# A fused attention and expert kernel: the last block's logits on VectorE, two turnings in one place, shorter routing rounds

## The diff under test

- The last block's partial sums are read and added by VectorE with the same function as the other blocks' (`sum_logits`); ScalarE's copy, the 16 products on TensorE and the add behind them go.
- The search's tables are cleared by GpSimd instead of VectorE, and the table of ways is copied by ScalarE instead of VectorE.
- The first expert's first two turnings stand together, ahead of the third unit from the end; before, one stood ahead of the fifth and one ahead of the third.
- A routing round is 149 products long instead of 152: one product fewer between the second and the third count, two fewer between the sixth count and the rank.

```diff
--- before.py
+++ after.py
@@ -72,8 +72,8 @@
 DOWN_UNITS += [(N_BLK - 1, f, t) for f in range(FT) for t in range(CPB - 1)]
 DOWN_UNITS += [(N_BLK - 1, f, CPB - 1) for f in range(FT)]
 LATE_LOAD_AT = {8: (0,), 9: (1,), 10: (2,), 11: (3,), 12: (4, 5), 13: (6, 7), 14: (8, 9), 15: (10, 11)}
-LATE_TURN_AT = {len(DOWN_UNITS) - 5: 0, len(DOWN_UNITS) - 3: 1}
-END_QUAD, END_LOGITS = 3, 6
+FIRST_TURNS_AT = len(DOWN_UNITS) - 3
+END_QUAD = 3
 
 BITS = [5, 5, 6, 5, 5, 6]
 PASSES, HIGH = len(BITS), 3
@@ -91,8 +91,8 @@
 
 
 PER_UNIT = 3
-ROUND_AT, ROUND = 33, 152
-COUNT_AT, RANK_AT = [0, 17, 38, 55, 70, 87], 112
+ROUND_AT, ROUND = 33, 149
+COUNT_AT, RANK_AT = [0, 17, 37, 54, 69, 86], 109
 ROUTE = {}
 for _r in range(EXPERTS - 1):
     _at = ROUND_AT + _r * ROUND
@@ -246,6 +246,7 @@
         group, row = put("group", [P, TILES], I32), put("row", [P, TILES], I32)
         group16, row16 = put("group16", [P, TILES], BF16), put("row16", [P, TILES], BF16)
         list_f = put("list_f", [P, 2 * GROUPS])
+        summed_late = same[:, 0:BLK // BAND, :]
         put = region(C + 76 * KB, 16 * KB)
         here = put("here", [P, TILES, PLACES], BF16)
         in_group = put("in_group", [P, TILES, GROUPS], BF16)
@@ -276,7 +277,8 @@
         bank = [ctx.enter_context(nc.psum_tensor(f"bank{i}", [P, 512], F32)) for i in range(8)]
         up = bank[6:8]
         acc = bank[0:3]
-        partial_ps = bank[1]
+        n_partial = 1
+        partial_ps = bank[n_partial]
         w_og_part = bank[3]
         table_ps = bank[5:8]
         w_og_ps, bias_ps = bank[0][:, 384:384 + 4 * EXPERTS], bank[0][:, 320:320 + EXPERTS]
@@ -322,7 +324,6 @@
             at = half ^ h % 2
             return y_ps(n, h % 2)[at * HD:(at + 1) * HD, h // 2 * P:(h // 2 + 1) * P]
 
-        logit_ps = bank[2][:, 0:CPB * EXPERTS]
 
         const_in, gate_in, digits_in = sem("const_in"), sem("gate_in"), sem("digits_in")
         decays_in, upper_in, factors_in = sem("decays_in"), sem("upper_in"), sem("factors_in")
@@ -346,7 +347,7 @@
         w_og_ready, bias_totalled = sem("w_og_ready"), sem("bias_totalled")
         bias_summed, bias_ready = sem("bias_summed"), sem("bias_ready")
         quad_done, partial_copied = sem("quad_done"), sem("partial_copied")
-        logit_done, logit_copied = sem("logit_done"), sem("logit_copied")
+        logit_copied, ways_copied, search_cleared = sem("logit_copied"), sem("ways_copied"), sem("search_cleared")
         g_back_in = [sem(f"g_back_in{i}") for i in range(LOADS)]
         down_done, rows_done, x2_copied = sem("down_done"), sem("rows_done"), sem("x2_copied")
         x2_stored = [sem(f"x2_stored{i}") for i in range(OUT_STAGE)]
@@ -527,7 +528,7 @@
                         sp.wait_ge(w2_lo_done, w2_lows(q, m // 2))
                 elif i == 0:
                     sp.wait_ge(piece_lo, PIECES)
-                    sp.wait_ge(logit_done, 1)
+                    sp.wait_ge(logit_copied, N_BLK)
                 kind, t, c = w_piece(n)
                 if kind == "w1":
                     src = w1[bass.ds(e, 1), t * P:(t + 1) * P, c * HALF:(c + 1) * HALF]
@@ -678,6 +679,15 @@
 
             pool.wait_ge(up_done, STEPS)
             pool.memset(x2[:, LATE % OUT_STAGE, :], 0.0).then_inc(zeroed, 1)
+            pool.wait_ge(g_lo_done, STEPS)
+            pool.wait_ge(quad_done, QUADS * N_BLK)
+            pool.memset(over16[:, :], 0.0)
+            pool.memset(full[:, :, :], 0.0)
+            pool.memset(expert_cap[:, :], BIG)
+            pool.memset(owner[:, :], 0.0)
+            pool.memset(room[:, :], float(CAP))
+            pool.memset(left[:, :], float(CAP))
+            pool.memset(zero48[:, :], 0.0).then_inc(search_cleared, 1)
 
             def gather(p):
                 pool.wait_ge(list_ready, p + 1)
@@ -769,10 +779,10 @@
                 act.wait_ge(w_og_parted, c + 1)
                 act.activation(w_turned[:, 0, c * HALF:(c + 1) * HALF], w_og_part[:, :], ACT.Copy).then_inc(w_og_copied, 1)
 
-            def last_partial():
+            def ways_copy():
                 act.wait_ge(quad_done, QUADS * N_BLK)
-                act.wait_ge(logit_copied, N_BLK - 1)
-                act.activation(partial[:, :], partial_ps[:, :], ACT.Copy).then_inc(partial_copied, 1)
+                act.wait_ge(digits_in, 16)
+                act.activation(ways_ps, dig, ACT.Copy).then_inc(ways_copied, 1)
 
             act.wait_ge(table_done, 3)
             act.activation(q_decay[:, :, :].rearrange("p a b -> p (a b)"), table_ps[2][:, :], ACT.Copy).then_inc(q_decay_made, 1)
@@ -808,7 +818,7 @@
                     if f in ATT_AT[blk]:
                         x_copy((blk + 1) * CPB + ATT_AT[blk][f])
             g_high(STEPS - 1)
-            last_partial()
+            ways_copy()
 
             def x2_copy(tile):
                 act.wait_ge(rows_done, tile + 1)
@@ -1022,18 +1032,6 @@
                     last = pe.matmul(partial_ps[32 * j:32 * (j + 1), :], w_og[:, 4 * q + j, :], u_sb[:, (i + j) % U_RING, :],
                                      start=(q == 0), stop=True, skip_group_check=True)
                 last.then_inc(quad_done, 1)
-
-            def last_logits():
-
-                pe.wait_ge(partial_copied, N_BLK)
-                pe.wait_ge(state_added, adds(TILES))
-                pe.wait_ge(const_in, 16)
-                for c in range(CPB):
-                    for m in range(4):
-                        at = c * P + 32 * m
-                        last = pe.matmul(logit_ps[32 * m:32 * (m + 1), c * EXPERTS:(c + 1) * EXPERTS],
-                                         partial[:, at:at + 32], sel, start=True, stop=True, skip_group_check=True)
-                last.then_inc(logit_done, 1)
 
             def keep_busy(n, free):
 
@@ -1176,10 +1174,9 @@
                 if unit == END_QUAD:
                     quad(N_BLK - 1, QUADS - 2)
                     quad(N_BLK - 1, QUADS - 1)
-                if unit == END_LOGITS:
-                    last_logits()
-                if unit in LATE_TURN_AT:
-                    turn_first(LATE_TURN_AT[unit])
+                if unit == FIRST_TURNS_AT:
+                    for j in range(CT - 1):
+                        turn_first(j)
                 if tile == LATE:
                     pe.wait_ge(late_in[f // 4], 64)
                 elif t == 0:
@@ -1188,6 +1185,8 @@
                         pe.wait_ge(piece_lo, WI_PIECES + f + 1)
                 if step == 0 and OUT_BANK[t] in (6, 7):
                     pe.wait_ge(relu_done, STEPS - 7 + OUT_BANK[t])
+                if f == 0 and n_partial == OUT_BANK[tile % len(OUT_BANK)] and tile < len(OUT_BANK):
+                    pe.wait_ge(partial_copied, N_BLK)
                 if f == 0 and tile >= len(OUT_BANK):
                     pe.wait_ge(x2_copied, tile - len(OUT_BANK) + 1)
                 ts = slice(t * P, (t + 1) * P)
@@ -1321,11 +1320,6 @@
                 dve.scalar_tensor_tensor(g_sb[:, i % G_RING, 1, :], u_sb[:, i % U_RING, :], sc_b,
                                          g_sb[:, i % G_RING, 0, :].bitcast(F32), ALU.add, ALU.subtract).then_inc(g_lo_done, 1)
 
-            def last_logits():
-                dve.wait_ge(logit_done, 1)
-                dve.tensor_tensor(logit[:, (N_BLK - 1) * CPB:, :], logit_ps.rearrange("p (t e) -> p t e", e=EXPERTS),
-                                  bias_logit[:, :].unsqueeze(1).to_broadcast([P, CPB, EXPERTS]), ALU.add).then_inc(logit_copied, 1)
-
             ops = [0]
 
             def link(ins):
@@ -1342,6 +1336,7 @@
                 dve.transpose(partial[:, :], partial_ps[:, :]).then_inc(partial_copied, 1)
                 dve.wait_ge(partial_copied, blk + 1)
                 bands = [slice(i * BAND, (i + 1) * BAND) for i in range(P // BAND)]
+                summed = summed_late if blk == N_BLK - 1 else summed_early
                 part_of = partial[:, :].rearrange("p (b r) -> p b r", r=BAND)[:, :, 0:EXPERTS]
                 link(dve.tensor_tensor(summed[bands[1], :, :], part_of[bands[0], :, :],
                                        bias_logit[bands[0], :].unsqueeze(1).to_broadcast([BAND, BLK // BAND, EXPERTS]), ALU.add))
@@ -1427,19 +1422,10 @@
             g_low(STEPS - 1)
 
             dve.wait_ge(const_in, 16)
-            dve.wait_ge(g_lo_done, STEPS)
-            dve.wait_ge(quad_done, QUADS * N_BLK)
-            dve.memset(over16[:, :], 0.0)
-            dve.memset(full[:, :, :], 0.0)
-            dve.memset(expert_cap[:, :], BIG)
-            dve.memset(owner[:, :], 0.0)
-            dve.memset(room[:, :], float(CAP))
-            dve.memset(left[:, :], float(CAP))
-            link(dve.memset(zero48[:, :], 0.0))
-            dve.wait_ge(digits_in, 16)
-            link(dve.tensor_copy(ways_ps, dig))
-            last_logits()
+            sum_logits(N_BLK - 1)
             dve.wait_ge(logit_copied, N_BLK)
+            dve.wait_ge(ways_copied, 1)
+            dve.wait_ge(search_cleared, 1)
 
             def over(k_, keys, least=None):
```

(2 more changed lines are left out.)

## The computation

```python
# 1: retention attention, 4 x 8 heads of 64, 768 positions
state = gamma * state + einsum('bhd,bhe->bhde', k[t], v[t])
y[t] = scale * einsum('bhd,bhde->bhe', q[t], state)
# 2: dense layer, 512 -> 2048 -> 512
g = s * relu(x @ w_in) ** 2 + b
x = g @ w_out
# 3: eight experts, 512 -> 1024 -> 512, 384 tokens each
logits = x @ w_gate
for idx in argsort(-logits.flatten()):      # greedy, best logit first
    tok, e = idx // 8, idx % 8
    if assigned[tok] < 0 and counts[e] < 384:
        assigned[tok] = e; counts[e] += 1
out[mask_e] = relu(x[mask_e] @ w1[e]) @ w2[e]
```

## The kernel as it stood

| | before |
|---|---|
| median of 3 runs | 913.11 us |
| the profiled execution, and its span | 913.02 us, 911.1 us |
| TensorE busy | 904.3 us, 99% |
| VectorE, ScalarE, GpSimd busy | 634.6, 293.5, 238.5 us |
| chain that ended last, by engine | PE 96%, DVE 2%, DMA 1% |
| TensorE clock granted | 9 tenths or more in all 40 slices |

### One profiled run, no edit

How to read it: one execution, slowest core, us unless ns; L and a number is a source line. 1 busy time by engine, 2 the same in 40 slices (tenths; PEclk the granted TensorE clock), 3 DMA queues, 4 the chain that set the end, 5 groups by cost and what they waited for, 6 DMA issues and landing times.

```text
span 911.1 us, 18273 instructions
## 1 busy us (share of the span) xinstructions
PE 904.3 (99%) x7163; PEld 741.0 (81%) x7163; DVE 634.6 (70%) x1601; ACT 293.5 (32%) x545; POOL 238.5 (26%) x225
## 2 busy tenths in 40 slices
PE   9999999999999999999999999999999999999998
PEld 6777777778777777787787787787998998999997
DVE  6876666757666476778888888885668767867830
ACT  3553334334434454010101010101444443453521
POOL 5232322322321000001111021012454554453511
PEclk9999999999999999999999999999999999999999
DMA  9986766657755478857675768285645545555400
GB/s 338 331 325 228 253 229 237 225 216 258 262 207 210 162 258 297 291 187 249 204 247 200 254 206 253 85 254 174 227 145 176 192 162 184 176 166 180 151 35 35
DMA packets 81317, 192.91 MB, mean 212 GB/s; under 512 B 8880, under 2 KB 17584, under 8 KB 81232
## 3 DMA queue, kind: packets, MB, share of 16 engines
q1 hardware_dynamic: 77200, 178.98, 57.7%
q0 software_dynamic: 3840, 12.59, 4.0%
q10 hardware_dynamic: 192, 0.19, 0.1%
HBM read 128.54 MB, written 63.18 MB: 210 GB/s over the span
## 4 chain that ended last, share of the span: by engine, by line
PE 96%; DVE 2%; DMA 1%; issue 0%; POOL 0%; POOLq 0%; ACT 0%; DVEq 0%
PE bank L1092 29%; PE bank L1198 26%; PE bank L1231 15%; PE bank L1246 14%; PE bank L1022 2%; PE bank L932 1%; PE bank L890 1%; PE bank L920 1%; PE bank L956 1%; PE bank L1120 1%; PE bank L895 1%; DMA x<-x_rows,token_list 1%; PE bank L981 0%; PE bank L992 0%; DMA factor<-in_factors 0%
## 5 line engine op out<-in xcount | busy, mean ns | idle before, releaser
L1092 PE MATMUL bank<-x,wi_hi 128*128 128x512 f32 x768 | 239.9, 394 | 0.0
L1092 PEld LDWEIGHTS bank<-x,wi_hi 128*128 128x128 f32 x768 | 141.9, 188 | 40.9 <-ACT u_sb L759 10.1
L1092 PE MATMUL bank<-x,wi_lo 128*128 128x512 f32 x384 | 149.4, 390 | 0.0
L1317 DVE SCALAR_TENSOR_TENSOR u_sb<-u_sb,cst 128x512 f32<-128x512 f32 x96 | 78.1, 814 | 92.9 <-ACT u_sb L759 92.7
L701 POOL TENSOR_TENSOR w_lo<-w_raw,w_hi 128x512 fp32r<-128x512 f32 x72 | 93.1, 1302 | 154.6 <-ACT w_hi L827 154.4
L1198 PE MATMUL bank<-wo_b,g_back 128*128 128x512 f32 x552 | 133.0, 394 | 0.0
L1198 PEld LDWEIGHTS bank<-wo_b,g_back 128*128 128x128 f32 x552 | 101.5, 188 | 20.6 <-issue 0.8
L827 ACT ACTIVATE w_hi<-w_raw 128x512 fp32r<-128x512 f32 x128 | 75.9, 636 | 127.8 <-DMA w_raw<-in_w 127.6
L759 ACT ACTIVATE u_sb<-bank 128x512 f32<-128x512 f32 x96 | 57.4, 598 | 181.7 <-PE bank L1092 146.7
L1231 PE MATMUL bank<-xg_lo,w_hi 128*128 128x384 f32 x256 | 86.2, 337 | 0.0
L1231 PE MATMUL bank<-xg_hi,w_hi 128*128 128x384 f32 x256 | 86.1, 336 | 0.0
(11 more groups left out here) (212 smaller groups left out, 1298.9 us busy)
## 6 DMA issues: line engine op xcount, KB each, us to landing
g_rows<-g_sb SPq DMA_DIRECT2D x96, 512.0 KB, 3.1
g_back<-g_rows SPq DMA_DIRECT2D x80, 512.0 KB, 4.2
w_raw<-in_w SPq DMA_DIRECT2D x128, 256.0 KB, 3.1
x_rows<-x SPq DMA_DIRECT2D x25, 256.0 KB, 4.8
g_back<-g_rows SPq DMA_DIRECT2D x16, 384.0 KB, 4.6
kT<-in_k_turned SPq DMA_DIRECT2D x22, 256.0 KB, 4.3
qT<-in_q_turned SPq DMA_DIRECT2D x22, 256.0 KB, 4.7
vin<-in_v SPq DMA_DIRECT2D x22, 256.0 KB, 3.7
```

The costliest lines, as they stand in the source:

```text
L1092: last = pe.matmul(up[i % 2][:, :], w[:, t, fs], x[:, half, t, :], start=(n_ == 0), stop=(n_ == len(products) - 1))
L1317: dve.scalar_tensor_tensor(u, u, sc_s, u, ALU.mult, ALU.mult).then_inc(u_done, 1)
```

## Forecast, written ahead of the run

TensorE was taken to bound the kernel, so only its idle gaps and small helper products could bring time. Terms: -0.3 - 0.8 + 1.1, about 0, leaning slightly faster to 912.8 us; range 911.6 to 914.0.

## Timing with the edit

Change in run time: +0.33%.

The changed kernel took 915.62 us (median of 7 runs, 915.23 to 917.09) against 912.68 us (7 runs, 912.17 to 913.74): ratio 1.0033, 95% interval 1.0023 to 1.0042. It is slower by 2.9 us.

The account below looks back on a forecast made before the run.

Parts of the forecast that it names:

- rival: VectorE's odd operations of about 1 us fall into most rounds, TensorE waits 0.5 us or more in seven; 915.5 us; slower: 0.05.
- TensorE bounds the kernel, and only its gaps count: Whole kernel: TensorE busy almost throughout, its products the same in number; only idle gaps and small helper products can bring time.
- The last block's logits: Head of the routing: VectorE's own sum, 2.5 us, replaces the logit products; the comparison comes about 0.3 us earlier.
- The two turnings together: Tail: TensorE's 0.79 us wait for gathered rows before the first turning goes, with lists some 21 products earlier; 0.8 us gained.
- The shorter rounds: Routing rounds: TensorE waits about 0.7 us in the fourth round and about 0.4 us in one more; 1.1 us given back.
- The 0.7 us forecast for the fourth round: Before the fourth round's rank: nothing to spare, so fewer products before the rank and per round make TensorE wait about 0.7 us.
- That slack was the price: Routing rounds: shortening them takes no product away and only uses up slack; 1.1 us given back.

## Review

### Why the prediction was wrong

The forecast was 912.8 us, 911.6 to 914.0; the time was 915.62. Its rival, 915.5 us, had VectorE's odd operations in most rounds and TensorE waiting 0.5 us or more in each of seven. Its time is 0.1 us off, and the kind of loss is what happened; the sizes are not: TensorE waited in five rounds and at the last rank, 0.26 to 0.85 us each, and the rival took the odd operations for VectorE's own too.

- **TensorE bounds the kernel, and only its gaps count.** Right: busy 904.3 us before and 904.6 after.
- **The last block's logits, 0.3 us gained.** Right: the first count behind the quads came 0.43 us earlier. VectorE's sum takes 2.6 us and replaces a way over ScalarE, TensorE and VectorE of 3.0 us.
- **The two turnings together, 0.8 us gained, helped by earlier lists.** The size was 0.46 us (a wait of 0.95 us became 0.49). The lists did come earlier and were of no use: the gather also needs the last rows stored, and that store landed 3.2 us after its issue, against 2.0 before, so the gather started 4.33 us behind the rows' last copy, against 3.35. With the rounds put back the store took 2.1 us and the whole 0.95 us was gained.
- **The shorter rounds, 1.1 us given back in two rounds.** This is the step that failed. TensorE's waits at the routing products went from 0.40 to 3.78 us, at nine places. The forecast took VectorE's odd operations of about 1 us as they stood in the trace, in the rounds where they stood, and subtracted the slack. They weren't VectorE's own: each was held by GpSimd's subtraction of about 1.29 us, and most of those did not slide with the rounds. So the collisions moved. In the second to fourth rounds one fell between the sixth count and the rank, where the change had cut two products, and the rank waited 0.26, 0.60 and 0.74 us; the first count behind the second round's rank waited another 0.25 us behind a second collision. In the next two rounds one fell between the fifth and the sixth count, 17 products apart before and after: 0.69 and 0.79 us of waits where the change cut nothing. The last rank waited 0.45 us without a collision. The 0.7 us forecast for the fourth round, where 0.74 was measured, came out by luck: the slack of nothing read there stood behind an add held for 0.91 us instead of 0.15, which ran free in the changed kernel, while `fresh` was held in its place, 1.29 us instead of 0.24.
- **That slack was the price.** Only in part: when GpSimd wrote zeros instead of subtracting, so that it read nothing, the same short rounds had one wait of 0.44 us at the routing products and the kernel took 912.54 us, beside 913.27 for the kernel before.

The main cause of the 2.9 us is the shortening of the rounds: put back alone it gave 911.93 us, 1.3 us faster than the kernel before beside it, and made alone it gave 916.93 us against 913.27. It acts through VectorE operations with two SBUF inputs that wait for a GpSimd subtraction: by TensorE's starts 3.4 us more waiting, less 0.46 us at the turnings and 0.43 us at the head, is 2.5 us. By the times the shorter rounds cost the changed kernel 4.3 us, 2.94 lost and 1.34 not gained, where 1.1 was forecast; 3.3 us of it are waits at the routing products, 0.5 us the wait at the turnings, and about 0.5 us is not placed.

### What to carry to other kernels

When one operation of a kind takes several times what its kin take, look at what the other engines do in that very stretch before you take its length, and its place, as given. Work placed by counting one engine's instructions moves against work that a third engine does on its own schedule, so slack read from one layout doesn't hold for the next. And an earlier input is worth something only if it was the last one to arrive.

### What the runs showed that was not expected

- A VectorE operation with two SBUF inputs that started behind a GpSimd subtraction stood still for all that was left of it: 0.24 us became 1.29. With one of two inputs in PSUM, and with a single input of 32x1, operations ran at their usual length beside the same instruction, and ones with two SBUF inputs did so beside a GpSimd memset.
- Operations with one input were held or slowed too. The shift-and-mask `folded`, one input of 128x24 int32, took 1.30 us instead of 0.18 beside a subtraction in the kernel before with short rounds, and 0.61 us beside a memset of 0.53 us in the kernel before with zeros. A one-input operation of 128x48 (`slot<-member`) took 0.44 instead of 0.19 us beside GpSimd's `where`, in every kernel. What parts these from the one-input operations that ran free was not tested.
- The store that the gather waits for took longer to land in every kernel with short rounds, 3.2 to 4.5 us against 2.0 to 2.1. Time from issue to landing of the last of the rows' stores, issued within 0.03 us behind their last copy, in the kernel before, in the changed kernel, and in the kernel before with short rounds alone (the first line takes in the last two stores):

```profile
DMA to landing us min/median/max: 2.0/2.0/2.0
```

```profile
629.84 3.22 DMA x_rows<-x
```

```profile
627.57 4.48 DMA x_rows<-x
```

The last rows' copies ended at 625.87 us before and 629.81 us after. The gather's first part in GpSimd's timeline, before and after:

```profile
629.22 1.17 POOL L694 DMA_INDIRECT x<-x_rows,token_list  x1 [0.17 <-issue]
```

```profile
634.14 1.17 POOL L704 DMA_INDIRECT x<-x_rows,token_list  x1 [5.91 <-issue]
```

In the first GpSimd came straight from its list work; the store had landed at 627.93, and the gather began 1.29 us behind that. In the second GpSimd had stood for 5.91 us, the store landed at 633.06, and the gather began 1.08 us behind that. So the 4.33 us behind the copies, against 3.35, are the store's and not GpSimd's. With the rounds at 152 and all else changed the gather started 3.34 us behind the copies, and with the short rounds alone 5.57 us. Why the store takes longer was not tested.
